# Mask rows written by one VectorE pass, and three transfers in other places of the queue

## What was changed

GpSimd's `make_mask` goes away. VectorE's `prep_code` writes the mask rows directly: it compares the projection with one constant of each row and multiplies by another. Where the old rows used one minus the bit, the projection's weights are now negated, so the constants of the projection need a second scaled copy of `proj` (`proj_n`) and eight small VectorE instructions in place of four. The four mask transfers now wait for `prep_coded` instead of `mask_done`, and in each head they stand ahead of `load_made` in the queue instead of behind it. The two small loads of the scales and mask constants are issued between `load_w3(2)` and `load_w3(3)`, with a semaphore of their own.

```diff
             load_w3(2)
+            sp.dma_start(qk_scales[:, :], scale_rows).then_inc(scales_loaded, 16)
+            sp.dma_start(mask_co[:, :], mask_rows).then_inc(scales_loaded, 16)
             load_w3(3)
...
-            sp.dma_start(mask_co[:, :], mask_coefs).then_inc(const_loaded, 16)
-            sp.dma_start(qk_scale[:, :], qk_scales).then_inc(const_loaded, 16)
...
             def move_masks(m, s):
-                sp.wait_ge(mask_done, m + 1)
+                sp.wait_ge(prep_coded, m + 1)
...
                 for s in range(2):
+                    if s or not first:
+                        move_masks(2 * i + s + 1, 1 - s)
                     if making:
                         load_made(i - 1, s)
-                    if s or not first:
-                        move_masks(2 * i + s + 1, 1 - s)
...
-            def make_mask(m, before, moved):
-                pool.wait_ge(prep_coded, m + 1)
-                if before is not None:
-                    pool.wait_ge(stacks_moved[before], moved)
-                held()
-                nc.gpsimd.tensor_scalar(mask[:, :], bits[0:2 * BITROWS, :], mask_co[0:2 * BITROWS, 0:1],
-                                        mask_co[0:2 * BITROWS, 1:2], ALU.mult, ALU.add).then_inc(mask_done, 1)
...
-            act.wait_ge(const_loaded, 16 * 4)
+            act.wait_ge(scales_loaded, 32)
...
-            def prep_code(m):
+            def prep_code(m, before, moved):
                 dve.wait_ge(prep_mm, GROUPS * m + 3)
-                if not isinstance(m, int) or m:
-                    dve.wait_ge(mask_done, m)
-                nc.vector.tensor_scalar(bits[0:2 * BITROWS, :], ps_prep[0:2 * BITROWS, 0:HALF], 0.0, None, ALU.is_gt)\
-                    .then_inc(prep_coded, 1)
+                if before is not None:
+                    dve.wait_ge(stacks_moved[before], moved)
+                rows = slice(0, 2 * BITROWS)
+                nc.vector.tensor_scalar(mask[:, :], ps_prep[rows, 0:HALF], mask_from[rows, :], mask_size[rows, :],
+                                        ALU.is_ge, ALU.mult).then_inc(prep_coded, 1)
...
-                dve.wait_ge(const_loaded, 16 * 4)
+                dve.wait_ge(const_loaded, 16 * 2)
+                dve.wait_ge(scales_loaded, 32)
...
+                nc.vector.tensor_scalar(proj_n[:, :], proj_f[:, :], qk_scale, -1.0, ALU.mult, ALU.mult)\
+                    .then_inc(proj_scaled, 1)
```

More of the change, by code:

```diff
@@ L21, in build_program @@
 def build_program(nc, q, k, v, proj, moe_w1, moe_w2, moe_w3, moe_w_out, probs, moe2_w1, moe2_w2,
-                  mask_coefs, qk_scales, sum_rec, out):
+                  mask_rows, scale_rows, sum_rec, out):
     B, H, S, DH = q.shape
@@ L139, in build_program @@
         proj_s = place("proj_s", [P, BITS], F32, fold_at)
+        proj_n = place("proj_n", [P, BITS], F32, fold_at)
         w3_more = [place(f"w3_more{n}", [P, F], F32, fold_at) for n in range(4)]
@@ L164, in build_program @@
         ident = place("ident", [P, P], F32)
-        mask_co = place("mask_co", [P, 2], F32)
-        qk_scale = place("qk_scale", [P, 1], F32)
+        mask_co, qk_scales = place("mask_co", [P, 2], F32), place("qk_scales", [P, 1], F32)
+        mask_from, mask_size, qk_scale = mask_co[:, 0:1], mask_co[:, 1:2], qk_scales[:, 0:1]
         gate = place("gate", [P, B * TILES, E], F32)
@@ L248, in build_program @@
               ps45[:, 0, :], ps45[:, 1, :], ps6[:, 0, :], ps7[:, 0, :]]
-        const_loaded, probs_loaded = sem("const_loaded"), sem("probs_loaded")
+        scales_loaded, const_loaded, probs_loaded = sem("scales_loaded"), sem("const_loaded"), sem("probs_loaded")
         first_wout_loaded = [sem(f"first_wout_loaded{n}") for n in range(2)]
@@ L272, in build_program @@
         prep_mm, prep_copied, prep_coded = sem("prep_mm"), sem("prep_copied"), sem("prep_coded")
-        mask_done = sem("mask_done")
         score_mm, score_scaled, exp_done = sem("score_mm"), sem("score_scaled"), sem("exp_done")
@@ L642, in _ @@
                                     pattern=[[-1, P]], channel_multiplier=1).then_inc(ident_ready, 1)
-            def make_mask(m, before, moved):
-                pool.wait_ge(prep_coded, m + 1)
-                if before is not None:
-                    pool.wait_ge(stacks_moved[before], moved)
-                held()
-                nc.gpsimd.tensor_scalar(mask[:, :], bits[0:2 * BITROWS, :], mask_co[0:2 * BITROWS, 0:1],
-                                        mask_co[0:2 * BITROWS, 1:2], ALU.mult, ALU.add).then_inc(mask_done, 1)
             split_v(0, 0, 0, True)
             split_qk(0, 0)
-            make_mask(0, None, 0)
             split_qk(1, 1)
@@ L704, in attention @@
                     m = 2 * i + s
-                    if not (last and s):
-                        make_mask(m + 1, s, MOVES * (i + 1))
                     if making:
@@ L852, in prep_copy @@
                 nc.scalar.activation(qk_T[s][:, j * HALF:(j + 1) * HALF], ps_prep[:, 0:HALF], ACT.Copy,
-                                     scale=qk_scale[:, 0:1]).then_inc(prep_copied, 1)
+                                     scale=qk_scale).then_inc(prep_copied, 1)
             def exp_tile(g, slot, s, t):
@@ L1209, in encode @@
                         if not (last and s + ahead > 1):
-                            prep_code(m + ahead)
+                            prep_code(m + ahead, 1 - s, MOVES * (i + s + 1))
                     def add_parts(ahead, hf):
@@ L1235, in constants, with part, source @@
             def constants():
-                dve.wait_ge(const_loaded, 16 * 4)
+                dve.wait_ge(const_loaded, 16 * 2)
+                dve.wait_ge(scales_loaded, 32)
                 dve.wait_ge(zeros_set, 3)
-                nc.vector.tensor_scalar(proj_s[:, :], proj_f[:, :], qk_scale[:, 0:1], None, ALU.mult)\
+                nc.vector.tensor_scalar(proj_s[:, :], proj_f[:, :], qk_scale, None, ALU.mult)\
                     .then_inc(proj_scaled, 1)
[L1242 to L1250, removed]
+                nc.vector.tensor_scalar(proj_n[:, :], proj_f[:, :], qk_scale, -1.0, ALU.mult, ALU.mult)\
+                    .then_inc(proj_scaled, 1)
+                def part(tile, n, d):
+                    rows, col = slice(n * DH, (n + 1) * DH), n * MASK + d * BITS
+                    return tile[rows, :, col:col + BITS]
+                def source(n, d):
+                    signed = proj_s if n == d else proj_n
+                    return signed[n * DH:(n + 1) * DH, :].unsqueeze(1).broadcast_to([DH, 2, BITS])
+                dve.wait_ge(proj_scaled, 2)
                 for n in range(2):
-                    nc.vector.tensor_copy(part(proj_hi, n), source(n)).then_inc(proj_hi_ready, 1)
-                dve.wait_ge(proj_hi_ready, 2)
+                    for d in range(2):
+                        nc.vector.tensor_copy(part(proj_hi, n, d), source(n, d)).then_inc(proj_hi_ready, 1)
+                dve.wait_ge(proj_hi_ready, 4)
                 for n in range(2):
-                    nc.vector.tensor_tensor(part(proj_lo, n), source(n), part(proj_hi, n).bitcast(F32), ALU.subtract)\
-                        .then_inc(proj_ready, 1)
+                    for d in range(2):
+                        nc.vector.tensor_tensor(part(proj_lo, n, d), source(n, d), part(proj_hi, n, d).bitcast(F32),
+                                                ALU.subtract).then_inc(proj_ready, 1)
             def mixing_weights():
@@ L1270, in first_code @@
                 if first_step(n) == 2:
-                    prep_code(n // len(FIRST_STEPS))
+                    m = n // len(FIRST_STEPS)
+                    prep_code(m, 0 if m else None, MOVES)
             nc.vector.memset(bits[:, :], 0.0).then_inc(bits_zeroed, 1)
@@ L1593, in first_prep @@
                 if n == 4:
-                    pe.wait_ge(proj_ready, 2)
+                    pe.wait_ge(proj_ready, 4)
                 if first_step(n) == 2:
@@ L1889, in bucket_codes @@
 def bucket_codes(bits):
-    coefs = np.zeros((P, 2), np.float32)
+    tiny = float(np.finfo(np.float32).tiny)
+    rows = np.zeros((P, 2), np.float32)
     for first in (0, 32):
-        for n, (factor, offset) in enumerate(((1.0, 0.0), (-1.0, 1.0), (-BIG, BIG), (BIG, 0.0))):
-            coefs[first + n * bits:first + (n + 1) * bits] = factor, offset
+        for n, (reach, one) in enumerate(((tiny, 1.0), (0.0, 1.0), (0.0, BIG), (tiny, BIG))):
+            rows[first + n * bits:first + (n + 1) * bits] = reach, one
     scales = np.full((P, 1), -1.0, np.float32)
     scales[0:P // 2] = 1.0 / np.sqrt(P // 2)
-    return coefs, scales
+    return rows, scales
 NAMES = ["q", "k", "v", "proj", "moe_w1", "moe_w2", "moe_w3", "moe_w_out", "moe2_domain_probs", "moe2_w1", "moe2_w2"]
```

## The program it belongs to

```python
q, k, v: (2, 8, 768, 64); proj: (64, 6)
q_bits = einsum('bhsd,dk->bhsk', q, proj) > 0        # 6 bits for a row
k_bits = einsum('bhsd,dk->bhsk', k, proj) > 0
mask = bucket(q_bits)[..., :, None] == bucket(k_bits)[..., None, :]
scores = where(mask, q @ k.T / sqrt(64), -1e9)
attn = exp(scores - max(scores)); attn /= sum(attn) + 1e-9
x = (attn @ v) as (1536, 512)
x = ((x @ w1) * (x @ w2) @ w3) @ w_out               # 512 -> 1024 -> 512
p = probs / (sum(probs) + 1e-9)                      # 4 experts
out = sum over e of p[:, e] * (relu(x @ W1[e]) @ W2[e])
```

## Baseline

| | before |
|---|---|
| time, median of 3 runs | 979.41 us (979.1 to 979.82) |
| profiled execution, its own time | 977.77 us |
| its span in the trace | 976.0 us |
| granted TensorE clock | 1.00 |
| PE busy | 967.8 us, 99% |
| DVE busy | 585.9 us, 60% |
| ACT busy | 457.5 us, 47% |
| POOL busy | 365.4 us, 37% |
| PE idle, 0 to 58 us | 1.87 us |
| PE idle, 58 to 203 us (pairs 0 to 4) | 0.07 us |
| PE idle, 203 to 290 us (pairs 5 to 7) | 4.54 us |

### Profiler output for the unedited kernel

One profiled execution on the slowest core, in us unless ns is written; L12 is line 12 of the kernel. 1 busy time (PEld: TensorE's weight loads), 2 busy tenths in 40 slices (PEclk: granted clock), 3 DMA queues, 4 the chain that ended last, 5 costly groups with the idle time before them and its releaser, 6 DMA issues.

```text
span 976.0 us, 15576 instructions
## 1 busy us (share of the span) xinstructions
PE 967.8 (99%) x5332; PEld 901.9 (92%) x5332; DVE 585.9 (60%) x925; ACT 457.5 (47%) x844; POOL 365.4 (37%) x362
## 2 busy tenths in 40 slices
PE   9999999999999999999999999999999999999998
PEld 6889999999999999999998988989889899898997
DVE  5678888888886780769654453544635436354442
ACT  4368888888875552555540431503314134042230
POOL 1214576576754310335170340613505126043130
PEclk9999999999999999999999999999999999999999
DMA  8545776764354420301110201102011020100102
GB/s 223 128 102 146 184 189 183 183 154 95 78 152 146 135 86 1 114 1 44 45 44 0 66 23 43 45 0 66 22 43 32 11 64 21 43 23 21 44 23 108
DMA packets 93604, 76.41 MB, mean 78 GB/s; under 512 B 34288, under 2 KB 79344, under 8 KB 93552
## 3 DMA queue, kind: packets, MB, share of 16 engines
q1 hardware_dynamic: 93552, 75.73, 28.2%
HBM read 54.56 MB, written 7.39 MB: 63 GB/s over the span
## 4 chain that ended last, share of the span: by engine, by line
PE 94%; SPq 2%; POOL 2%; DMA 1%; issue 1%; DVE 0%; ACT 0%; POOLq 0%; ACTq 0%
PE ps L346 24%; PE ps L344 24%; PE ps L345 24%; PE ps L1622 6%; PE ps L1608 3%; PE ps L1611 3%; PE ps L1637 3%; PE ps L1639 3%; PE ps L1588 1%; PE ps L1572 1%; PE ps L1578 0%; SPq L393 0%; SPq L500 0%; DMA k_main<-mask 0%; POOL xc_lo L685 0%
## 5 line engine op out<-in xcount | busy, mean ns | idle before, releaser
L764 POOL TENSOR_TENSOR v_sum<-kept,kept 128x384 f32<-128x384 f32 x48 | 48.9, 1018 | 353.5 <-ACT kept L926 353.5
L926 ACT COPY kept<-ps 128x384 f32<-128x384 f32 x144 | 68.4, 478 | 211.2 <-PE ps L346 210.3
L1475 DVE SCALAR_TENSOR_TENSOR acc<-ps,gate,acc 128x512 f32<-128x512 f32 (+1 forms) x97 | 72.2, 745 | 140.4 <-PE ps L346 140.4
L345 PE MATMUL ps<-v_lo,hid_hi 128*128 128x512 f32 (+1 forms) x388 | 150.2, 387 | 0.0
L344 PE MATMUL ps<-v_hi,hid_hi 128*128 128x512 f32 (+1 forms) x388 | 150.2, 387 | 0.0
L346 PE MATMUL ps<-v_hi,hid_lo 128*128 128x512 f32 (+1 forms) x388 | 150.1, 387 | 0.0
L1167 DVE TENSOR_SCALAR_CACHE_REDUCE expo<-ps 128x768 f32<-128x768 f32 x96 | 91.8, 956 | 33.0 <-PE ps L1611 31.2
L1323 DVE TENSOR_TENSOR u_sum<-ps,kept 128x384 f32<-128x384 f32 x48 | 26.8, 558 | 123.1 <-PE ps L346 123.0
L857 ACT ACTIVATE expo<-expo,neg_max 128x768 f32<-128x768 f32 x96 | 90.3, 941 | 5.1 <-DVE expo L1167 4.9
L1181 DVE TENSOR_TENSOR pT_lo<-ps,pT_hi 128x768 fp32r<-128x768 f32 x96 | 90.4, 947 | 3.2 <-ACT pT_hi L871 2.9
L871 ACT CAST pT_hi<-ps 128x768 fp32r<-128x768 f32 x96 | 76.5, 797 | 27.1 <-PE ps L1622 25.8
(11 more groups left out here) (167 smaller groups left out, 2348.8 us busy)
## 6 DMA issues: line engine op xcount, KB each, us to landing
w_raw<-gate_sums SPq DMA_DIRECT2D x16, 512.0 KB, 3.7
e_raw<-in_moe_w SPq DMA_DIRECT2D x64, 128.0 KB, 2.4
v_raw<-in_moe_w SPq DMA_DIRECT2D x32, 256.0 KB, 3.4
w_raw<-in_moe_w SPq DMA_DIRECT2D x48, 128.0 KB, 3.6
made_raw<-in_moe_w SPq DMA_DIRECT2D x16, 256.0 KB, 3.4
gate_sums<-made SPq DMA_DIRECT2D x8, 512.0 KB, 2.9
raw_qk<-in_q SPq DMA_DIRECT2D x16, 192.0 KB, 3.4
raw_qk<-in_k SPq DMA_DIRECT2D x16, 192.0 KB, 3.6
```

Source lines behind the costliest of these rows:

```text
L345: nc.tensor.matmul(out_ps, lhs_hi, rhs_lo, start=False, stop=False, skip_group_check=onto)
L764: nc.gpsimd.tensor_tensor(v_sum[:, :], kept[s][1][:, :], kept[s][2][:, :], ALU.add).then_inc(v_done, 1)
L926: nc.scalar.copy(kept[s][n][:, :], ps[4 * s + n][:, 0:HALF]).then_inc(kept_done, 1)
L1475: nc.vector.scalar_tensor_tensor(acc[:, t, cols], down_bank(h, t, n)[:, cols], gate_f[:, bass.ds(t * E + e, 1)], acc[:, t, cols], ALU.mult ...
```

## On the chip

Slower: a run takes 2.0% more time than it did.

The changed kernel took 998.77 us (median of 4 runs, 996.88 to 999.19) against 979.25 us before (978.03 to 979.82): the ratio is 1.0197, with a 95% interval of 1.018 to 1.0215. It is slower by 19.5 us.

A forecast was written before the change was run, and what follows sets the result against it. TensorE was taken to bound the kernel. Eight delays of 2.7 us less 1.6 of slack gave 20 us, less 3.1 of mask waits about 17 slower, shaded to 15.5: 995 us predicted, between 980 and 1003.

The forecast's parts named there:

- The delay is added in each head: Pairs 1 to 4: the next load waits for this split's moves, so the delay repeats: 8 x 2.7 - 1.6 = 20 us.
- the slack: First head with loads: split ends at about 96.2, the projection needing it starts at 97.8, so 1.6 us.
- The delay of one head: Each of eight heads in pairs 1 to 4: masks ahead of the load make the split some 2.7 us later.
- The first term: Queue, pairs 1 to 4: four mask transfers ahead of the load push it back by about 3.2 us.
- The second: Load of w1 and w2: landing a little quicker behind small transfers, an estimated 0.5 us taken off.
- gaps in the queue: Between a split's moves and the next load: may absorb a part of the delay, so 17 us became 15.5.
- The unshaded 17: Whole kernel: about 17 us slower, from 20 us of added delays less 3.1 us of mask waits.
- What the change gives back: Pairs 5 to 7: mask rows straight from VectorE remove TensorE's three waits for mask transfers, 3.1 us together.
- the start: Start of the kernel: early scales and extra small constants end or make no TensorE wait that was seen.

## Afterwards

### Why the prediction was right, and where its size was off

**The main cause.** The change puts four mask transfers ahead of the loads of w1 and w2 in the queue, in eight heads. GpSimd sums the loaded blocks before it splits the q and k that TensorE projects next, so the split comes later, and TensorE waits for it: 16.9 us in seven waits, where the kernel before had none. With that one order put back and all else of the change kept, the kernel took 975.46 us; with the order alone changed in the kernel before, 1005.52 us against 979.52; and with the order kept but the sums moved behind the split on GpSimd, and their store behind the split's moves in the queue, 975.37 us. So it is neither the new VectorE instruction nor the transfers as such, but the split's place behind a late load.

**The delay is added in each head: right.** The prediction said that the next load waits for the moves of this split, so that a delay of one head comes back in the next. The chain that ended last, in the kernel after, shows the circle (start, duration, what):

```profile
97.22 0.83 POOL q_main L612
...
98.23 1.83 POOL q_cross L615
...
100.08 3.18 DMA k_cross<-q_cross
...
103.46 0.53 SPq L393
...
104.18 0.85 SPq L393
...
106.63 0.71 SPq L393
...
107.46 0.44 SPq L434
...
108.02 3.17 DMA made_raw<-in_moe_w
...
112.76 0.73 POOL made L687
...
114.33 0.83 POOL q_main L612
```

From one split to the next it runs over the split (97.22), the low part that GpSimd works out from it (98.23), the move of that part (100.08), the move of q (103.46), four mask transfers (104.18 to 107.34), the load (107.46), its landing (108.02 to 111.19), the sums, and the next split (114.33): 17.1 us, with TensorE in none of the steps shown. Before, the splits of the eight heads began from

```profile
95.38 0.83 POOL L612 CAST q_main<-qk_T 128x768 fp32r<-128x768 f32 x1
...
196.95 0.82 POOL L612 CAST q_main<-qk_T 128x768 fp32r<-128x768 f32 x1
```

to 196.95, so 101.57 / 7 = 14.51 us apart in the timeline of the kernel before; after, (220.03 - 97.22) / 7 = 17.54 us. With the sums behind the split, where TensorE sets the pace by way of ScalarE's copy, the heads are (196.0 - 95.2) / 7 = 14.40 us apart. TensorE's projections of the same heads, in the kernel before, began from

```profile
97.85 0.34 PE L1588 MATMUL ps<-q_main,proj_hi 128*128 128x384 f32 x1
...
198.59 0.34 PE L1588 MATMUL ps<-q_main,proj_hi 128*128 128x384 f32 x1
```

to 198.59, so 14.39 us apart. The circle (from one split to the next) was thus 0.1 us a head slower than TensorE even before the change, and the slack, 1.6 us in the first head (the split ended at 96.21), was down to 0.8 us in the eighth (197.77). There was no more room than that. With two of four masks ahead of the load the heads were 15.8 us apart and the kernel took 984.12 us: half a dose, and still a loss.

The Trainium skill (DMA: Bandwidth & Descriptors, section "Anatomy of one DMA — SWDGE (gpsimd) path") says that any wait on a semaphore takes place on the sequencer that issues, before the transfer is handed over. The trace agrees for SyncE's queue: the move of q, which waits for the low part, went out at 103.46, after that part had landed at 103.26, and the masks and the load behind it stood until then.

**The delay of one head, forecast 2.7 us: measured 3.0.** It was put together from 3.2 us for four transfers, less an estimate of 0.5 us, for which the prediction had no row, that a load behind small transfers would gain. The first term held: from the first sum of a head to the next load the timeline shows a mean of 10.26 us before and 13.41 after, 3.15 us more. The second was too large: from the load to its first sum the seven heads behind the first took a mean of 4.27 us before and 4.14 after, a gain of 0.13 us. (The median landing of these loads did fall from 3.4 to 3.0 us. But one took 4.24, and there the split came 18.7 us after the last; what adds up is the mean.) The forecast's sum came to 17 us of loss (eight delays of 2.7, less a slack of 1.6 and the mask waits of 3.1); it then shaded them to 15.5 for gaps in the queue that would absorb a part. That was the weaker step: only the first head came out better, its split 1.8 us later instead of 2.7, and from then on no gap absorbed anything. The unshaded 17 was the better number, against 19.5 measured (20.6 in the profiled executions).

**What the change gives back, forecast 3.1 us: about right.** With the order put back the kernel was 4.1 us below the kernel before. Its profiled span is 3.0 us shorter, and 2.3 us of that come from the mask waits, which fell from 3.1 to 0.8 us. Where the rest lies is not shown. The prediction saw nothing to win in the start. TensorE's first score product began at 52.38 us in the changed kernel instead of 52.94, but in the other three kernels with the new start it began between 52.19 and 53.14, so one trace of each does not tell.

**The parts of the 20.6 us.** Waits for the split 16.9, less mask waits 3.1, and TensorE busy 6.6 us longer (974.4 against 967.8) with the same 5332 matmuls: 20.4. The longer busy time is that of a lower clock. Stretches of the kernel after show it (stretch and its length; PE busy, PEld (TensorE's weight loads), DVE, ACT, POOL; granted clock; DMA share; GB/s):

```profile
158.00:166.00 8.00, 7.49 (x52) 7.03 (x50) 7.12 (x12) 7.46 (x15) 1.26 (x2) 1.00 0.52 136
166.00:175.00 9.00, 6.42 (x23) 6.33 (x24) 3.90 (x8) 3.40 (x7) 7.95 (x9) 0.62 0.67 168
...
200.00:208.00 8.00, 4.61 (x29) 4.38 (x28) 4.48 (x9) 4.11 (x8) 7.56 (x9) 1.00 0.56 148
...
222.00:226.00 4.00, 4.00 (x17) 4.00 (x16) 2.09 (x4) 2.76 (x5) 3.92 (x4) 0.57 0.98 224
```

In the second TensorE had stood for 3.09 us, and then the clock was granted at a mean of 0.62, between the levels of 2.4 and 1.2 GHz; before the change it was 1.00 all through. The Trainium skill (TensorE: Matmul & The Clock Gate, section "What's actually happening") says that the engine's clock is let through at half rate after idleness. The trace agrees in four of the seven heads with a wait; after the longest wait, 3.39 us in the third stretch shown, the clock stayed at 1.00.

In the heads that another load follows, the circle set the pace, and a faster TensorE would have waited longer for the same split; a cost of the clock by itself is not shown there. In the eighth head no such load follows, TensorE has no further wait, and the lower clock (0.57 from 222 to 226 us) does cost time:

```profile
220.91 0.44 PE L1583 MATMUL ps<-q_main,proj_hi 128*128 128x384 f32 x1 [2.93 <-POOL q_main L612]
...
236.69 0.34 PE L1583 MATMUL ps<-q_main,proj_hi 128*128 128x384 f32 x1
```

From this projection to the next it took 15.78 us, where the same head took 14.76 us before: about 1.0 us, which the prediction's sum did not have. The projection at 220.91 is 22.3 us later than before (198.59). With the 1.0 us, and less the mask waits of 3.1, that is 20.2 of the 20.6 us. With two masks ahead of the load the clock stayed at 1.00, and the heads were still paced by the circle.

### What to carry to other kernels

Before a transfer is put ahead of another in one queue, follow the one that is pushed back to whoever waits for it, and from there on to the next turn of the loop: a step that ends in the next issue of the same queue adds its delay in every turn, and the slack is spent once. Count the queue's time by transfers and not by bytes: the four mask transfers, 18 KB each, occupied it for 3.2 us, the two halves of the load, 256 KB each, for 1.0 us. An engine that works in program order passes a late load on to everything behind it; work that does not need the load belongs ahead of the work that does. That the reader of the delayed transfer, GpSimd, sat idle for it 34 us before the change was the warning. Its idle time cost TensorE nothing yet, but the split behind it had only 1.6 us of slack in the first head and 0.8 in the last.

### What the runs showed of the hardware that was not expected

VectorE's compare and multiply from PSUM (TensorE's result memory) with two constants of each row, 64 x 384 elements, took 666 ns, where the compare alone, with a 16-bit output, had taken 545. It cost nothing that the runs show: with the load put ahead of the masks again, the kernel with the longer instruction took 975.46 us, 4.1 us less than the kernel before.

The length of a wait alone did not decide whether TensorE's clock fell. After waits of 2.69, 2.77, 3.09 and 2.93 us stretches of 8 or 9 us show 0.79, 0.81, 0.62 and 0.83; after waits of 0.69, 1.31 and 3.39 us they show 1.00. In the run with half of the masks ahead, where no wait was longer than 1.2 us, the clock stayed at 1.00.
